# Gate and value products of a mixture stage: three parts of 256 token columns in place of two of 384

**Profiler page.** How to read it: one execution, slowest core, us unless ns; L and a number is a source line. 1 busy time by engine, 2 the same in 40 slices (tenths; PEclk the granted TensorE clock), 3 DMA queues, 4 the chain that set the end, 5 groups by cost and what they waited for, 6 DMA issues and landing times.

```text
span 913.1 us, 15071 instructions
## 1 busy us (share of the span) xinstructions
PE 876.2 (96%) x4928; PEld 796.4 (87%) x4928; DVE 580.6 (64%) x950; ACT 430.5 (47%) x769; POOL 351.0 (38%) x289
## 2 busy tenths in 40 slices
PE   5899999999999989999999999999999999999998
PEld 3778777777877879999999998999999999889987
DVE  1799999999999977888303434434888700544333
ACT  2678777887877864434222222224344322222222
POOL 5533344433344213455533322333545543323321
PEclk9999999999999999999999999999999999999999
DMA  4000000100002001211122212214122112222111
GB/s 124 27 27 27 26 26 26 52 26 26 26 26 73 1 1 46 69 48 56 53 64 77 67 63 69 69 34 156 52 69 63 51 53 75 70 69 64 51 57 69
DMA packets 70853, 48.53 MB, mean 53 GB/s; under 512 B 5552, under 2 KB 65456, under 8 KB 70832
## 3 DMA queue, kind: packets, MB, share of 16 engines
q1 hardware_dynamic: 70832, 48.26, 17.4%
HBM read 45.10 MB, written 3.15 MB: 53 GB/s over the span
## 4 chain that ended last, share of the span: by engine, by line
PE 85%; DVE 9%; issue 4%; ACT 1%; DMA 0%; POOL 0%; SPq 0%; DVEq 0%; ACTq 0%; POOLq 0%
PE psum L1009 21%; PE psum L1011 21%; PE psum L1010 21%; PE psum L876 9%; PE psum L959 6%; DVE negmax L683 3%; DVE pt_lo L673 2%; PE psum L929 2%; PE psum L932 2%; DVE o_sum L724 1%; PE psum L899 1%; PE psum L943 1%; ACT pt_hi L483 1%; PE psum L898 1%; DVE rbias L694 1%
## 5 line engine op out<-in xcount | busy, mean ns | idle before, releaser
L413 POOL TENSOR_TENSOR w_lo<-w_raw,w_hi 128x1024 fp32r<-128x1024 f32 x74 | 177.6, 2400 | 275.3 <-ACT w_hi L517 275.3
L1009 PE MATMUL psum<-x_hi,w_hi 128*128 128x384 f32 x640 | 214.7, 335 | 1.7 <-DVE gf L829 1.7
L1011 PE MATMUL psum<-x_hi,w_lo 128*128 128x384 f32 x640 | 214.2, 335 | 0.0
L1010 PE MATMUL psum<-x_lo,w_hi 128*128 128x384 f32 x640 | 213.9, 334 | 0.0
L517 ACT ACTIVATE w_hi<-w_raw 128x1024 fp32r<-128x1024 f32 x74 | 78.3, 1060 | 173.3 <-PE psum L1011 173.2
L800 DVE RECIPROCAL expg<-expg 128x768 f32<-128x768 f32 x24 | 118.9, 4953 | 40.2 <-ACT expg L576 40.2
L1009 PEld LDWEIGHTS psum<-x_hi,w_hi 128*128 128x128 f32 x640 | 120.1, 188 | 4.4 <-issue 2.3
L1010 PEld LDWEIGHTS psum<-x_lo,w_hi 128*128 128x128 f32 x640 | 120.2, 188 | 1.3
L1011 PEld LDWEIGHTS psum<-x_hi,w_lo 128*128 128x128 f32 x640 | 120.1, 188 | 0.0
L827 DVE TENSOR_SCALAR neg<-psum,alpha_c 128x384 f32<-128x384 f32 x64 | 39.3, 614 | 103.7 <-PE psum L1011 103.7
L483 ACT ACTIVATE pt_hi<-psum 128x384 fp32r<-128x384 f32 x192 | 83.8, 489 | 43.1 <-PE psum L876 42.6
(11 more groups left out here) (78 smaller groups left out, 1470.9 us busy)
## 6 DMA issues: line engine op xcount, KB each, us to landing
w_raw<-moe_w_in SPq DMA_DIRECT2D x30, 256.0 KB, 2.7
w_raw<-moe_w_out SPq DMA_DIRECT2D x30, 256.0 KB, 2.8
w_raw<-moe_w_gate SPq DMA_DIRECT2D x24, 256.0 KB, 3.0
w_raw<-moe_w_val SPq DMA_DIRECT2D x24, 256.0 KB, 3.3
w_raw<-moe_w_out SPq DMA_DIRECT2D x32, 192.0 KB, 2.6
raw<-q SPq DMA_DIRECT2D x16, 192.0 KB, 2.4
raw<-k SPq DMA_DIRECT2D x16, 192.0 KB, 2.5
raw<-v SPq DMA_DIRECT2D x16, 192.0 KB, 3.1
```

The source lines that it names most:

```text
L413: nc.gpsimd.tensor_tensor(w_lo[:, slot, :], w_raw[:, slot, :], w_hi[:, slot, :].bitcast(fp32), ALU.subtract).then_inc(wlo_ok, 1)
L1009: nc.tensor.matmul(dst, ah, bh, start=first and n == 0, stop=False)
L1010: nc.tensor.matmul(dst, ah, bl, start=False, stop=False)
L1011: ins = nc.tensor.matmul(dst, al, bh, start=False, stop=last and n == len(pairs) - 1)
```

**Starting point.**

| | before |
|---|---|
| median of 3 runs | 910.92 us (910.84 to 911.0) |
| the profiled execution: span | 913.1 us |
| granted TensorE clock, mean | 1.000 |
| busy PE (matmul) | 876.2 us, 96% |
| busy PEld (weight load) | 796.4 us, 87% |
| busy DVE | 580.6 us, 64% |
| busy ACT | 430.5 us, 47% |
| busy POOL | 351.0 us, 38% |

**Reference program.**

```python
def _moe_ref(x, w_gate, w_val, w_out):      # 512 -> 1536 -> 512
    g = x @ w_gate
    silu = g * (1.0 / (1.0 + np.exp(-g)))
    val = x @ w_val
    return (silu * val @ w_out).astype(np.float32)

# reference(): attention, then _moe_ref, then _moe2_ref
```

**Modification.** Each product of 768 columns lies as one run across its two banks, 512 columns in the first and 256 in the second, and is made in three parts of 256 columns. `flat` gives the two banks as one row of 768 columns; the readers on ScalarE and VectorE use the same view.

```diff
+THIRD = S // 3
...
+        def flat(first):
+            return psum[:, first:first + 2, :].rearrange("p b n -> p (b n)")[:, 0:S]
...
-                nc.scalar.activation(expg[:, s], psum[:, 4 * s:4 * s + 2, 0:HALF], ACT.Exp,
+                nc.scalar.activation(expg[:, s].rearrange("p h n -> p (h n)"), flat(4 * s), ACT.Exp,
                                      scale=-1.0).then_inc(exp_step, 1)
...
-                nc.vector.tensor_tensor(expg[:, s], psum[:, 4 * s:4 * s + 2, 0:HALF], expg[:, s],
-                                        ALU.mult).then_inc(silu_step, 1)
+                wide = expg[:, s].rearrange("p h n -> p (h n)")
+                nc.vector.tensor_tensor(wide, flat(4 * s), wide, ALU.mult).then_inc(silu_step, 1)
...
-                nc.vector.tensor_tensor(sf[:, s], psum[:, 4 * s + 2:4 * s + 4, 0:HALF], expg[:, s],
-                                        ALU.mult).then_inc(sf_ok, 1)
+                nc.vector.tensor_tensor(sf[:, s].rearrange("p h n -> p (h n)"), flat(4 * s + 2), wide, ALU.mult).then_inc(sf_ok, 1)
...
                 for w in range(2):
-                    for hf in range(2):
-                        ins = product(psum[:, 4 * s + 2 * w + hf, 0:HALF],
-                                      [(w_tile(gc % 2, 512 * w + k * P), x_cols(KB * b + k, hf)) for k in range(KB)],
+                    for third in range(3):
+                        cols = slice(third * THIRD, third * THIRD + THIRD)
+                        ins = product(flat(4 * s + 2 * w)[:, cols],
+                                      [(w_tile(gc % 2, 512 * w + k * P),
+                                        (x_hi[:, KB * b + k, cols], x_lo[:, KB * b + k, cols])) for k in range(KB)],
                                       True, True)
                     ins.then_inc(up_ok, 1)
```

**Effect.** Change in run time: +0.74%.

After the change the kernel takes 918.69 us (median of 6 runs, 918.41 to 918.95); the kernel before, timed beside it, 911.0 us. The medians are 7.7 us apart; the ratio over all runs is 1.0074, 95% interval 1.0054 to 1.0093, and the kernel is slower. Executions of the kernel before fall into two groups about 4 us apart; one of these six took 915.78 us, which lowers the ratio, and the profiled execution, with its span of 913.1 us, is of the longer group.

What follows compares the result with a forecast made beforehand. TensorE alone was taken to bound the up stage: 1728 matmuls at 119.6 ns (106.7 + 12.9) make 206.6 us against 199.2 us before, 7.4 us more, so 918 us with the load hidden; range 909.5 to 965 us.

Steps and rivals of the forecast that it cites:

- What bounds the stage: Up stage: TensorE alone sets the pace, busy for all 50.00 us of a window; nothing else on the path changes.
- The price of a matmul: Up stage: 12.9 ns per matmul on top of streaming, so 119.6 ns a step at 256 columns, 7.4 us more.
- That the weight load still hides: Up stage: loading 128 weight columns occupies the path about 101 ns, just under the 106.7 ns stream of 256 columns.
- The term of 12.9 ns: Up stage: surplus of each 384-column step over its 160 ns stream, taken as a price per matmul at 256 columns.
- The chance of one in four that the load binds clearly: Up stage: weight load sets the step; 43 us longer at 140 ns, 100 us at 172.9 ns; chance about one in four.
- The strongest way to no loss: Up stage: surplus goes by columns, 256 take 115.3 ns, stage 199.2 us, kernel 911 us; chance of within 0.2%: 0.18.

**Why the prediction was right.**

**Main cause.** The change adds 576 matmuls, each with a weight load, to a stage in which TensorE alone sets the pace, and each matmul costs about 13 ns beyond the streaming of its columns. The columns stay the same, the overhead is paid 1728 times instead of 1152. Per step 384 columns took 173.3 ns and 256 columns take 120.0 ns; 1728 x 120.0 - 1152 x 173.3 ns is 7.7 us, and the kernel went from 911.0 to 918.69 us. In the traces each of the two up stages became 3.8 us longer. Two runs carry the attribution: the change made for the gate product alone, so 288 more matmuls instead of 576, took 915.08 us against 910.92, 4.2 us more; and the new layout with parts of 512 and 256 columns, so as many matmuls as before, took 911.77 us, not to be told from before. In all runs a matmul has a weight load of its own, so 13 ns is the price of the two together; no run here shows what a matmul without a new load would cost.

**What bounds the stage** was put as TensorE alone, with nothing else on the path. Right: after the change the chain in the stage is still only the three matmul lines, and when the count was kept, the flat layout with its readers cost nothing that the steps don't account for.

**The price of a matmul** was taken from the starts of neighbours, not from their durations, as 12.9 ns at 384 columns, and carried over to 256: 119.6 ns a step, 7.4 us more, 918 us. Measured: 120.0 ns, 7.7 us, 918.69 us. The durations would have misled: records of 335 ns at 384 columns and 283 ns at 256 overlap their neighbours; 1728 x 283 - 1152 x 335 ns would have been 103 us more.

**That the weight load still hides** was argued from an estimate of 101 ns for 128 weight columns, just under the 106.7 ns in which 256 columns stream. The runs put the floor that goes with 128 weight columns at 111.5 ns: with four parts of 192 columns, which stream in 80 ns, the step stayed there and the kernel took 968.51 us, and with half of the loads narrowed to 64 columns those steps fell to 88.3 ns and the kernel to 941.86 us (one run). So the estimate was 10 ns low, and the floor is not under the stream, as was argued, but 5 ns over it. No clear loss came because it is still under the step of 120.0 ns. The way of estimating was sound, but the pair of records was poor: the records of 128 and 64 columns in that narrowed run, 190 and 136 ns, give 108 ns. The trace of before held a nearer measure too, three transposes of type fp32 in the attention part:

```profile
202.77 0.49 PE L876 MATMUL psum<-ident,ksplit 128*128 128x128 f32 x3
```

Each has its own 128 weight columns and 128 moving ones. One record lasts 0.273 us (the median of this line), so the two steps between the three take 0.22 us, about 109 ns each. At one column per cycle 128 columns would stream in 53 ns, so this step is a hint, though not a proof, of the same floor.

"Hidden" is not quite the word all the same: with half of the loads narrowed at 256 columns, the steps behind them fell from 120 to 115 ns and the kernel to 913.98 us, while at 384 columns the same edit changed nothing (911.05 us). The term of 12.9 ns held as a sum; that at 256 columns some 5 ns of it come and go with the width of the load, the prediction did not see. That the surplus of 384 columns fit the step of 256 to within 0.4 ns is to this extent luck. The chance of one in four that the load binds clearly came to nothing at this width; it would have come true at 192. The Trainium skill, page "TensorE: Matmul & The Clock Gate", section "LDWEIGHTS (loading the stationary operand)", has the load take its columns divided by 1.2 GHz, by which an estimate for 128 columns is 107 ns. The step of 111.5 ns at 192 columns is within 5 ns of it.

**The strongest way to no loss**, a surplus that goes by columns, rested on 0.450 ns a column at 384 and 0.456 at 512. The second number came from another stage. In the up stage itself, with parts of 512 and 256 columns, 512 took 229.2 ns on average, 0.448 a column, against 0.451 at 384 and 0.469 at 256: a price per matmul, spread over fewer columns in the narrow ones. What was read as a price that grows with the columns was for the greater part a difference between two products (233.5 ns there, 229.2 here).

**What to carry to other kernels.**

In a stage where TensorE never waits, count matmuls and read the price of one from the distance between starts: columns at the granted clock plus a surplus per matmul, here 13 to 16 ns with fp32r operands. By these steps fewer, wider parts are the cheap direction, though no run here made fewer; the other way a cliff is near as soon as stream and surplus together get shorter than the floor that goes with the weights, here 111.5 ns for 128 weight columns, as 192 columns showed with 6% of the kernel. Compare steps of different widths only within the same product, and over a whole product: of the twelve steps at 512 columns the last six are 5 ns shorter than the first six. When two profiled spans disagree with the timed difference, time the stage in the trace by its first and last starts.

**What the hardware showed beyond that.**

- The surplus of a step is not one constant. In the up stage with 128 weight columns it is about 13 ns at 256 and 384 columns; at 512 it is 18 ns in the first six steps of a product and 13 ns in the last six (231.7 and 226.7 ns). With 64 weight columns it is 8.3 ns at 192 and 256 columns (88.3 and 115 ns), but 13.3 ns again at 384. In the product of the second stage, where w_hi and w_lo move and g is the weight, 512 columns take 233.5 ns throughout, 20 ns over the stream. What sets these levels isn't settled by these runs; that at 256 columns the last 5 ns come from a near tie of the load (111.5 ns) and the step without it (115 ns with a narrow load) is only argued.
- 192 columns of fp32r still stream fast: with narrow loads the step of 88.3 ns is 1.10 times the 80 ns of one column per cycle at 2.4 GHz, the granted clock being 1.00 within half a per cent. That a column takes one cycle shows in the steps themselves: from 256 to 384 columns with wide loads they grow by 53.3 ns, from 192 to 256 with narrow ones by 26.7 ns, both about 0.417 ns a column.
